# Reordered hand-over from linear attention to the dense FFN in a fused attention, FFN and expert kernel

## The diff under test

- The last key exponentials of steps 16 and 17 come ahead of the query exponentials on ScalarE.
- U's products are issued in two parts: the first two row tiles ahead of step 16's output, the rest behind it.
- In step 17, z stands ahead of the state instead of behind it, on TensorE and on ScalarE (there ahead of the state's evacuation).
- The turns uT of the first block move into step 17, between its two outputs. The third mix writes another bank, and the first block's side products no longer wait for the evacuation two before them.
- The wait for w_ch1 goes from all 8 pieces ahead of uT to 7 pieces ahead of the first hidden chunk, and all 8 ahead of hidden chunk 8.
- The tile kv moves in SBUF, apart from uT's tiles. Two stages of the routing work (at block 4, chunks 2 and 3) stand behind the gate's work of their chunk instead of ahead of it.

```diff
--- before.py
+++ after.py
@@ -206,9 +206,10 @@
         kv_raw = sb("kv_raw", [P, 2, NF])
         k_part = sb("k_part", [P, GT, 2, NF])
         k_sum = [sb(f"k_sum{i}", [P, 2, NF]) for i in range(2)]
-        kv = sb("kv", [P, 2, 2, VW])
         v_raw = sb("v_raw", [4 * RANK, S])
         v_pair = sb("v_pair", [4 * RANK, T, P])
+        sb("apart_from_uT", [P, 64])
+        kv = sb("kv", [P, 2, 2, VW])
         attn.close()
         stack.pop()
 
@@ -465,9 +466,11 @@
                  (4, 3): "order", (4, 7): "rank",
                  (4, 8): "parts", (4, 10): "rows0", (4, 11): "rows1", (4, 13): "ids",
                  (5, 4): "slots", (5, 6): "first_rows"}
+        AFTER_GATE = ("second", "order")
         PICKED = LG * BLK * (NBLK // J)
         LAST_BANKS = (2, 3, 5)
-        EARLY = 2 + BLK
+        EARLY = len(first_jobs)
+        EARLY_MIX = 2 + BLK
         SIDE = (2, 3)
         HB = (4, 5)
         CH = (0, 1, 6)
@@ -493,6 +496,8 @@
         def side_bank(job, n):
             if job is not None and job[0] == "uT" and job[1] == 0:
                 return bank[:, (2, 3, 0, 1)[job[2]]]
+            if job == ("mix", 0, 2):
+                return bank[:, HB[0]]
             return bank[:, SIDE[n % 2]]
 
         def is_step(s, n):
@@ -526,9 +531,13 @@
                     for job in side_jobs(b, f):
                         side(job, n)
                         n += 1
-                    early(HOOKS.get((b, f)))
+                    stage_ = HOOKS.get((b, f))
+                    if stage_ not in AFTER_GATE:
+                        early(stage_)
                     if gate_of(b, f) is not None:
                         gate(gate_of(b, f))
+                    if stage_ in AFTER_GATE:
+                        early(stage_)
                     output(b, f)
                     if f + 1 == NFC and b + 1 < NBLK:
                         hidden(b + 1, 0)
@@ -931,7 +940,10 @@
                     act.activation(kv[:, :, :, D], bank[:, KV_BANK:KV_BANK + 2, K_SUMS], ACT.Copy).then_inc(kv_out, 1)
 
                 older, newer, newest = active(units, s, 2), active(units, s, 1), active(units, s, 0)
-                if older:
+                if older and not newest:
+                    exp_k(s - 2, par, 2)
+                    exp_q(0)
+                elif older:
                     exp_q(0)
                     if is_step(s, 2):
                         exp_k(0, par, 1)
@@ -939,9 +951,9 @@
                 if newest:
                     evac_T(s, 0)
                 if older:
-                    evac_kv_raw()
                     if is_step(s, UNITS + 1):
                         side(first_jobs[1], 1)
+                    evac_kv_raw()
                     exp_q(1)
                     evac_kv()
                 if newer and not is_step(s, 1):
@@ -986,6 +998,8 @@
                     act.dma_start(gate_row(k + 2), gate_source(k + 2)).then_inc(gate_loaded[k % 2], 16)
 
             attention_steps(act, step)
+            for n in range(EARLY_MIX, EARLY):
+                side(first_jobs[n], n)
             ffn_order(hidden, lambda b, f: None, side, early, gate=gate)
 
             def piece_hi(ord_, par, n):
@@ -1649,9 +1663,9 @@
                         pe.wait_ge(t_out, NT * s)
                     transposes(s, par, 0)
                 if older:
-                    state()
                     if is_step(s, UNITS + 1):
                         side(first_jobs[1], 1)
+                    state()
                     if newest:
                         pe.wait_ge(t_out, NT * s + 1)
                     else:
@@ -1668,13 +1682,18 @@
                         pe.wait_ge(t_out, NT * s + 1)
                     transposes(s, par, 1)
                 if older:
+                    if is_step(s, UNITS):
+                        odd_part(0, 0, range(2))
                     if is_step(s, UNITS + 1):
-                        for n in range(2, EARLY):
+                        for n in range(2, EARLY_MIX):
                             side(first_jobs[n], n)
                     output(0)
+                    if is_step(s, UNITS + 1):
+                        for n in range(EARLY_MIX, EARLY):
+                            side(first_jobs[n], n)
                     output(1)
                 if is_step(s, UNITS):
-                    side(first_jobs[0], 0)
+                    odd_part(0, 0, range(2, T))
 
 
             def three(dst, lhs_hi, lhs_lo, rhs_hi, rhs_lo, start, stop):
@@ -1688,6 +1707,8 @@
                     pe.wait_ge(side_out, jobs_before["uT", b, KC - 1])
                 if n >= 2:
                     pe.wait_ge(hid_out, n - 1)
+                if b == 0 and f in (0, NFC // 2):
+                    pe.wait_ge(wst_split, W1P - 1 if f == 0 else W1P)
                 for c in range(KC):
                     if n == 0:
                         pe.wait_ge(side_out, jobs_before["uT", 0, c])
@@ -1713,27 +1734,30 @@
                         mm.then_inc(ch_done, 1)
                 mm.then_inc(ch_used, 1)
 
+            def odd_part(b, n, ts):
+                odd, even = side_bank(None, n), side_bank(None, n + 1)
+                if b == 0 and 0 in ts:
+                    pe.wait_ge(p_out, NG * UNITS - 1)
+                    pe.wait_ge(u_loaded, 64)
+                    pe.wait_ge(n_out, OUTS * H)
+                    pe.wait_ge(t_out, NT * UNITS)
+                for t in ts:
+                    for half, rr in enumerate(HALVES):
+                        to, at = (odd, HALVES[1 - half]) if t % 2 else (even, rr)
+                        mm = pe.matmul(to[at, 0:DM], u_pair[rr, t].rearrange("p a r -> p (a r)"),
+                                       rows[rr, b * T + t, :], start=(t < 2), stop=(t == T - 2))
+                    if t == T - 2:
+                        mm.then_inc(side_done, 1)
+
             def side(job, n):
                 kind, b, i = job
                 dst = side_bank(job, n)
-                if n >= 2 and not (kind == "uT" and b == 0):
+                if n >= 2 and b > 0:
                     pe.wait_ge(side_out, n - 1)
                 if kind == "odd":
-                    even = side_bank(None, n + 1)
-                    if n > 0:
-                        pe.wait_ge(side_out, n)
-                    if b == 0:
-                        pe.wait_ge(p_out, NG * UNITS - 1)
-                        pe.wait_ge(u_loaded, 64)
-                        pe.wait_ge(n_out, OUTS * H)
-                        pe.wait_ge(t_out, NT * UNITS)
-                    for t in range(T):
-                        for half, rr in enumerate(HALVES):
-                            to, at = (dst, HALVES[1 - half]) if t % 2 else (even, rr)
-                            zz = pe.matmul(to[at, 0:DM], u_pair[rr, t].rearrange("p a r -> p (a r)"),
-                                           rows[rr, b * T + t, :], start=(t < 2), stop=(t == T - 2))
-                        if t == T - 2:
-                            mm = zz
+                    pe.wait_ge(side_out, n)
+                    odd_part(b, n, range(T))
+                    return
                 elif kind == "z":
                     pe.wait_ge(side_out, jobs_before["odd", b, 0])
                     for at, other in zip(HALVES, HALVES[::-1]):
@@ -1802,7 +1826,6 @@
                     mm.then_inc(r_pe, 1)
 
             attention_steps(pe, step)
-            pe.wait_ge(wst_split, W1P)
             ffn_order(hidden, output, side, early)
 
 
```

## What the kernel has to compute

```python
def phi(x):
    proj = einsum('bhsd,df->bhsf', x, w_phi)
    proj = proj - max(abs(proj), axis=-1)
    return concatenate([exp(proj), exp(-proj)], axis=-1)
q_p, k_p = phi(q), phi(k)
kv, z = einsum('bhsf,bhsd->bhfd', k_p, v), sum(k_p, axis=2)
attn = einsum('bhsf,bhfd->bhsd', q_p, kv) / (einsum('bhsf,bhf->bhs', q_p, z) + 1e-6)

x = attn, heads side by side                  # [4, 576, 512]
u = x + (x^T @ U @ V)^T                       # U [576, 32], V [32, 576]
x2 = u + relu(u @ w_ch1) @ w_ch2              # 512 -> 2048 -> 512

e = argmax(x2 @ w_gate), or the expert before it where the local gate holds
out = p[e] * (relu(x2 @ w1[e]) @ w2[e])       # 8 experts, 512 -> 1024 -> 512
```

## The kernel as it stood

| | us |
|---|---|
| median of 3 runs | 867.81 (866.08 to 868.11) |
| profiled execution, its own time | 865.15 |
| span of its trace | 863.3 |
| TensorE matmuls busy (PE) | 841.3 (97%) |
| TensorE weight loads busy (PEld) | 727.6 (84%) |
| VectorE busy (DVE) | 403.6 (47%) |
| ScalarE busy (ACT) | 340.8 (39%) |
| GpSimd busy (POOL) | 243.0 (28%) |
| TensorE's share of the chain that ended last | 89% |

### One profiled run, no edit

How to read it: one execution, slowest core, us unless ns; L and a number is a source line. 1 busy time by engine, 2 the same in 40 slices (tenths; PEclk the granted TensorE clock), 3 DMA queues, 4 the chain that set the end, 5 groups by cost and what they waited for, 6 DMA issues and landing times.

```text
span 863.3 us, 19447 instructions
## 1 busy us (share of the span) xinstructions
PE 841.3 (97%) x7168; PEld 727.6 (84%) x7169; DVE 403.6 (47%) x730; ACT 340.8 (39%) x751; POOL 243.0 (28%) x286
## 2 busy tenths in 40 slices
PE   7999999799999999999999999999999999999996
PEld 5999999599899899789988889998778888888885
DVE  5677778321255345425535664552872442432221
ACT  4676777311146226315603522541432432532221
POOL 5877877694000000000000000029251121212111
PEclk9999999999999999999999999999999999999999
DMA  7553443049321012101201111514441341311111
GB/s 183 129 140 106 120 135 76 26 147 26 2 85 62 25 49 61 37 1 74 70 6 55 57 36 41 202 39 154 150 143 55 129 146 36 128 49 43 36 37 43
DMA packets 36088, 67.68 MB, mean 78 GB/s; under 512 B 11336, under 2 KB 11464, under 8 KB 36040
## 3 DMA queue, kind: packets, MB, share of 16 engines
q1 hardware_dynamic: 26168, 44.90, 19.5%
q10 hardware_dynamic: 6512, 11.64, 4.3%
q0 software_dynamic: 3360, 10.49, 3.7%
HBM read 57.58 MB, written 9.98 MB: 78 GB/s over the span
## 4 chain that ended last, share of the span: by engine, by line
PE 89%; POOL 3%; DVE 3%; ACT 2%; issue 1%; DMA 1%; ACTq 0%; POOLq 0%; DVEq 0%
PE bank L1681 23%; PE bank L1683 23%; PE bank L1682 23%; PE bank L1626 4%; PE bank L1571 3%; PE bank L1596 3%; PE bank L1870 2%; PE bank L1581 1%; PE bank L1733 1%; PE bank L1822 1%; PE bank L1612 1%; PE bank L1752 1%; PE bank L1559 1%; DVE stage L1159 1%; ACT stage L983 1%
## 5 line engine op out<-in xcount | busy, mean ns | idle before, releaser
L1128 DVE SCALAR_TENSOR_TENSOR hid_lo<-bank,hid_hi 128x384 fp32r<-128x384 f32 x96 | 53.5, 557 | 210.5 <-ACT hid_hi L959 210.5
L1681 PE MATMUL bank<-uT_hi,W 128*128 128x384 f32 x384 | 129.4, 337 | 0.3 <-DVE uT_lo L1147 0.3
L1683 PE MATMUL bank<-uT_hi,W 128*128 128x384 f32 x384 | 129.5, 337 | 0.0
L1682 PE MATMUL bank<-uT_lo,W 128*128 128x384 f32 x384 | 128.9, 336 | 0.0
L959 ACT ACTIVATE hid_hi<-bank 128x384 fp32r<-128x384 f32 x96 | 46.9, 488 | 184.9 <-PE bank L1683 184.8
L983 ACT ACTIVATE stage<-stage 128x512 f32<-128x512 f32 x135 | 84.6, 627 | 79.2 <-DVE stage L1159 72.7
L1681 PE MATMUL bank<-W,hid_hi 128*128 128x512 f32 x288 | 114.1, 396 | 0.6 <-DVE hid_lo L1128 0.6
L1683 PE MATMUL bank<-W,hid_lo 128*128 128x512 f32 x288 | 113.6, 395 | 0.0
L1682 PE MATMUL bank<-W,hid_hi 128*128 128x512 f32 x288 | 113.4, 394 | 0.0
L1159 DVE TENSOR_TENSOR stage<-rows,stage 128x512 f32<-128x512 f32 x135 | 89.0, 687 | 10.4 <-ACT stage L983 8.5
L1390 DVE TENSOR_TENSOR hT_lo<-bank,hT_hi 128x512 fp32r<-128x512 f32 x40 | 27.6, 691 | 105.3 <-ACT hT_hi L1020 105.3
(11 more groups left out here) (287 smaller groups left out, 1526.4 us busy)
## 6 DMA issues: line engine op xcount, KB each, us to landing
rows<-in_moe_w SPq DMA_DIRECT2D x12, 1024.0 KB, 6.0
stage<-gate_rows ACTq DMA_DIRECT2D x38, 256.0 KB, 3.3
stage<-in_moe_w_ch SPq DMA_DIRECT2D x16, 512.0 KB, 4.1
qk_raw<-in_q SPq DMA_DIRECT2D x32, 144.0 KB, 3.4
vv<-in_v SPq DMA_DIRECT2D x32, 144.0 KB, 2.8
x_rows<-rows SPq DMA_DIRECT2D x6, 768.0 KB, 3.2
qk_raw<-in_k SPq DMA_DIRECT2D x30, 144.0 KB, 3.4
late_stage<-in_moe_w SPq DMA_DIRECT2D x4, 1024.0 KB
```

The costliest lines, as they stand in the source:

```text
L1128: dve.scalar_tensor_tensor(out=hid_lo[:, n % 2], in0=bank[:, HB[n % 2], 0:TOK], scalar=0.0, in1=hid_hi[:, n % 2].bitcast(F32), op0=ALU.max ...
L1681: pe.matmul(dst, lhs_hi, rhs_hi, start=start, stop=False)
L1682: pe.matmul(dst, lhs_hi, rhs_lo, start=False, stop=False)
L1683: return pe.matmul(dst, lhs_lo, rhs_hi, start=False, stop=stop)
```

## Forecast, written ahead of the run

TensorE was taken to bound the kernel, with 4.97 us of idle time to win. Waits of 3.8 us plus some 0.8 us made 4.6 us, taken from 867.81 us; predicted 863.3 us, range 861.8 to 865.5 us.

## Measured

Change in run time: -0.82%.

| | before | changed |
|---|---|---|
| median, us (4 runs each) | 866.94 (865.47 to 868.11) | 860.07 (858.94 to 860.46) |
| profiled execution, its own time | 865.15 | 860.46 |
| span of its trace | 863.3 | 858.6 |

The ratio is 0.9918, 95% interval 0.9906 to 0.9930: 6.1 to 8.1 us faster. 863.3 us (861.8 to 865.5) had been forecast, so the side was right and the gain too small.

What follows compares the result with a forecast made beforehand.

Steps and rivals of the forecast that it cites:

- Main cause: GpSimd's last key sums wait 5.69 us for ScalarE's last key exponential; with it first they end about 6 us earlier.
- The forecast's list of waits: TensorE, 150 to 180 us: 1.9 ahead of turns, 0.8 within last state, 1.1 for key sums; about 0.8 of 1.2 others.
- an equal way to remove the 1.9 us: Ahead of the turns: the key exponential first, or the later w_ch1 wait alone, removes the 1.9 us wait.
- that idle time is the bound: TensorE, 150 to 180 us: busy 25.03 of 30 us; with no arithmetic removed, at most 4.97 us can be won.
- The term of 4.6 us: TensorE's waits before the first FFN product: 3.8 us removed, plus an estimated 0.8 us of smaller evacuation waits.
- never idle behind 180 us: TensorE has no idle time from 180 us in the window shown, so the first FFN product's gain should reach the end.
- The feared new bound: First FFN output needs w_ch2's first split, which still waits for the last attention output; up to 1 us may come back.

## Review

### Why the prediction was right in direction and too small

**The forecast:** 4.6 us less, all from TensorE's idle time between attention and FFN, with 4.97 us of idle as the most that could be won, and no change behind the first FFN product. (From the 867.81 us it started from that gives 863.2 us, not the 863.3 written.)

**Main cause, right:** ScalarE did the last unit's query exponential, which had to wait for turns queued behind U's 4.51 us of products, ahead of the last key exponential. GpSimd's key sums and weight pieces hung on that, and TensorE on them. With the key exponentials put first alone, the kernel took 861.71 us against 867.14 us, and the stretch from step 16's first turn to the first FFN product fell from 28.2 to 24.4 us. The whole change brings it to 22.9 us. So this one swap makes 3.8 of the 5.3 us that the stretch lost.

**The forecast's list of waits, right:** the waits for weight pieces, key sums and the key exponential (1.9, 1.1 and 0.8 us) were all removed. Of the smaller ones 0.2 us stayed. Together 4.77 us of idle time went, 4.6 had been forecast. The later wait for w_ch1, which I named as an equal way to remove the 1.9 us, is one only when it stands alone: the stretch took 26.3 us with just that, but with the keys first it added nothing (24.4 us), and with all 8 pieces awaited again in the changed kernel the stretch stayed at 22.9 us.

**The step that failed first: "that idle time is the bound".** The stretch from step 16's first turn to the first FFN product fell by 5.29 us, more than the bound; 4.77 us of it were idle, and the other 0.52 us were busy time, at the same matmul records and clock. A wait costs more than the idle time that a trace records for it. The 72 products of the last state took 2.43 us around their wait and 2.20 us in one run. At a wait of 0.64 us in the FFN, the last matmul ahead of it counts as busy for 0.34 us, while in the stream the next would have started after 0.17 us, and behind it the next start comes 0.34 instead of 0.24 us later: about 0.27 us on top. The surplus is not the same for each wait: with the 1.9 us wait for the weight pieces taken away alone the busy time fell by 0.07 us. The term of 4.6 us should have been 5.3. The page "TensorE: Matmul & The Clock Gate" of the Trainium skill, section "Step-by-step: what each phase is for", says that in a stream the draining of one matmul hides behind the filling of the next, and that a lone one shows it. The 0.17 us at the end of the last matmul ahead of that wait agree with it in kind.

**The step that was missing: the routing order.** I took TensorE to be never idle behind 180 us from a window that ended at 200 us, though a wait of 0.6 us for the hidden values' low part stood in the same trace at 485.7 us, and left out that the diff moves two routing stages. Moved alone, they shorten the way from the first FFN product to the last block's turns from 352.3 to 351.0 us, and 865.38 us were measured against 867.42 us (0.9971 to 0.9992). The sum put at nothing what in the traces was worth 1.3 us: 0.9 us at that wait and 0.2 us each at two places where no wait shows, only a 0.50 us matmul. In the changed kernel only the traces show it (352.4 us without the new order, 351.0 with it); the median without it, 860.44 us, does not stand out from 860.07 and 860.36 us.

5.3 + 1.3 = 6.6 us, within the 6.1 to 8.1 us measured. The time came out 3.2 us below the forecast 863.3 us: some 0.9 us because the kernel before measured 866.94 and not 867.81 us, 0.7 us by the first step, 1.3 us by the second, and the last few tenths are open.

**What the trace I read could not show:** in some executions idle time in this stretch lets the granted clock fall to 1.2 GHz. One further trace of the kernel before, an execution of 868.75 us, shows it at 0.56 to 0.58 over 174 to 178 us, behind the 1.9 us wait, for 1.1 us more; it had also reached step 16 1.4 us later than another trace of the same kernel. Filling that wait with useless matmuls, which saves no waiting, brought the median from 867.42 to 865.79 us (ratio 0.9978 to 1.0000). So removing idle time may be worth more on average than the trace of one execution says. How often the clock falls in the kernel before is not settled; its share of the median is read from few traces.

**The feared new bound, wrong:** the first w_ch2 piece still starts only behind the last attention output, now at 170.12 us, but it ends at 173.77 us, and TensorE shows no wait at the first FFN output, which starts at 174.13 us. The 1 us that I let come back did not.

**What the spans hide:** the two traced spans differ by only 4.7 us. The changed kernel's traced execution reached step 16 1.16 us later and took 0.78 us more behind the last block's turns, both in work that the change leaves alone; three traces of the unchanged kernel reached step 16 at 145.77, 146.20 and 147.59 us, and the changed kernel with U's products in one part again at 145.73 us.

### What to carry to other kernels

In an engine's program order, put first the work whose result another engine is waiting for: one swap of two exponentials on ScalarE moved GpSimd's weight splitting ahead by 6 us and gave most of the gain. When TensorE bounds a kernel, count a wait as its idle time plus up to 0.3 us (0.07 to 0.27 us here), look for matmuls that are longer and start later than their like without any wait shown (and check when their operand was ready: the first matmul behind another kind of product took 0.51 us in the changed kernel with no wait at all), and look through all stages that the diff names, not only the one in its title. Compare two traces between events that both contain, as whole spans mix the change with a start that varies.

### What the runs showed that I had not expected

- The granted clock can fall behind waits of 1 to 2 us (1.91 us: 0.56 and 0.58 over 174 to 178 us, for 1.1 us more; 1.17 us for key sums: 0.67 over 165 to 170 us, for 1.9 us more). Behind the same 1.91 us wait it did not fall in the two other traces of the kernel before.
- A wait can leave no idle time in the record: the matmul at 503.56 us, whose operand was ready at 503.51 us, starts 0.35 instead of 0.23 us behind the one before, is 0.50 instead of 0.39 us long, and puts everything behind it back by 0.2 us.
- The start varies: the first 24 projection matmuls of the attention took 1.61 us in one traced execution of the kernel before and 2.88 us in that of the changed kernel, and 1.2 us of difference stayed up to step 16.
